# Attention with 128-wide key windows: two triangular score spans merged into one square per head and split again on GpSimd

## Chip, cores and metric

The kernel runs on one core of a Trainium2 chip. The metric is the device time of one execution in microseconds (us). The engines are TensorE (PE; its weight loads are shown as PEld), VectorE (DVE), ScalarE (ACT), GpSimd (POOL) and SyncE (SP), which here only issues DMAs.

## What is computed

Sliding-window attention with four sink keys, over 2 batches, 8 heads, 768 positions and head width 64; its output goes through two mixture-of-experts layers (8 experts, 512 to 1024 to 512). The change touches only the attention.

```python
scores = scale * np.matmul(q, k.transpose(0, 1, 3, 2))
is_sink = pos[None, :] < int(n_sink)              # 4 keys
rel = pos[:, None] - pos[None, :]
in_window = (rel >= 0) & (rel < int(window))      # 128 keys
scores = np.where(is_sink | in_window, scores, -1e9)
a = np.exp(scores - np.max(scores, axis=-1, keepdims=True))
a = a / (np.sum(a, axis=-1, keepdims=True) + 1e-09)
return np.matmul(a, v)
```

## The kernel before

**Tiling.** Queries are taken in 6 blocks of 128. Heads go in pairs, so a block has 8 pairs: j = 0 to 3 of batch 0, j = 4 to 7 of batch 1. The four pairs of one batch in one block are called a unit here. The running number of a pair is g = 8i + j. A block has a kind: 0 for block 0, 1 for block 1, 2 for blocks 2 to 5. In kind 2 a query block sees the key block before it (the keys above the diagonal), its own key block (on and below the diagonal) and the 4 sink keys: 260 columns of scores per head, in that order.

**One pair.** TensorE makes the scores of the two heads (`scores`, L811) into PSUM. VectorE (`mask_scores`, L1877) adds the mask, turns the sign and keeps the row minimum, in one instruction per head, from PSUM to SBUF. ScalarE (`exps`, L1505) makes the exponentials and their row sums. TensorE turns the probabilities, one 128x128 transpose per head and key block, four in kind 2 (`transposes`, L823). ScalarE copies them out of PSUM into pT (`pt_copy`, L1515). TensorE multiplies them with v, four products in kind 2 (`values`, L839), into the PSUM bank O. All this is fp32; an fp32 product shows as two instructions, a transpose as one.

**Sinks.** Per unit, GpSimd copies the sink columns of the probabilities of all 8 heads into one tile (`pack_sinks`, L591), TensorE turns it (L850), ScalarE copies it, VectorE makes the low part of its split into high and low (`sink_lows`, L1904), and TensorE adds the sink product to O (`sink_values`, L854). Then `normalize` (L1896) scales O with the row sums, and `x_transposes` (L862), a copy to xT (L1528) and `x_logits` (L870) make the router's logits.

**Order.** Every engine has its order written out by hand in a `block_steps`. TensorE in step j: scores of pair j+2, transposes of pair j, at j = 3 and 7 the sink transpose, values of pair j-1, and for the unit before: at pair 0 the sink product, at pair 1 the x transposes, at pair 2 the logits. VectorE in step j: the mask group of pair j+2; at pair 0 `sink_lows` and `normalize` of the unit before; at pair 2 its logits copy. ScalarE in step j: `pt_copy` of pair j, `exps` of pair j+2. PSUM scores, negs, PT and pT all have two buffers by j % 2.

**Work between.** In blocks 2 and 3 ScalarE makes the high part (L1492, at pair 0) and VectorE the low part (L1867, at pair 1) of four 128x2048 chunks of the first expert's weights, one per unit. In block 5 the routing of the first 9 tiles runs in between: TensorE's `early_ranks` and `early_codes`, a chain of small VectorE instructions, and at its end two indirect gathers on GpSimd (L606) which wait for `early_src_ready`. TensorE waits for the same semaphore at j = 5. GpSimd's last sink copy is queued behind the gathers. After the last unit TensorE turns the gathered rows (L906) and the first expert starts at about 132 us.

**GpSimd before.** At the start it builds the masks and zeroes foreign heads in v_sink with `affine_select` (L539, L580, L583); in the attention it has only the sink copies and the gathers.

Of the kernel before, what the change touches and what calls it, by code (L numbers as in the profile page):

```python
# [7 lines left out]
BF16 = mybir.dt.bfloat16  # L8
I32 = mybir.dt.int32
ALU = mybir.AluOpType  # L10
ACT = mybir.ActivationFunctionType
# [8 lines left out]
COPIES = P // (HEADS * SINK)  # L20
WIN = 2 * P + SINK
PAIRS = HEADS // 2
D = HEADS * HD
# [45 lines left out]
def build(nc, qT, kW, v, w_gate, w_noise, noise, w1a, w2a, modality, w_gate2, bias2, w1b, w2b, out):  # L69
    ctx = ExitStack()  # L70
    with ctx:
# [19 lines left out]
        with ExitStack() as early:  # L91
            def sb_early(name, shape, dt=F32):
                return early.enter_context(nc.sbuf_tensor(name, shape, dt))

            sb_early("first_expert_room", [P, 2 * WCOLS])
            k_sb = sb_early("k_sb", [P, BATCH, PAIRS, WIN])
            v_sb = sb_early("v_sb", [P, TILES, D])
            negs = sb_early("negs", [P, 2, 2, WIN])
            probs = sb_early("probs", [P, BATCH, HEADS, WIN])
            sink_p = sb_early("sink_p", [P, BATCH, COPIES, HEADS * SINK])  # L100
            pT = sb_early("pT", [P, 2, 4 * P])
            masks = sb_early("masks", [P, 3, WIN])

# [191 lines left out]
        zero_ready = sem("zero_ready"); zeroed = sem("zeroed")  # L295
        small_in = sem("small_in"); wg_in = sem("wg_in"); noise_in = sem("noise_in"); noise_ready = sem("noise_ready"); q_zeroed = sem("q_zeroed")
        v_early = [sem(f"v_early{b}") for b in range(BATCH)]; ones_ready = sem("ones_ready"); v_late = sem("v_late"); vs_in = sem("vs_in"); vs_masked = sem("vs_masked"); vs_parted = sem("vs_parted")
        qk_in = [sem(f"qk_in{b}") for b in range(BATCH)]
        scores_ready = sem("scores_ready")
        masked = sem("masked")  # L300
        probs_ready = sem("probs_ready")
        pt_ready = sem("pt_ready"); pt_copied = sem("pt_copied"); pv_done = sem("pv_done")
        sink_packed = sem("sink_packed"); sink_t = sem("sink_t"); sink_copied = sem("sink_copied"); sink_low = sem("sink_low")
        sink_done = sem("sink_done")
# [232 lines left out]
        def _(pool):  # L537
# [18 lines left out]

            select(masks[:, 2, 0:P], -1, -1, [[1, P]], MASKED, masks_ready)
            select(masks[:, 2, P:2 * P], 0, 1, [[-1, P]], MASKED, masks_ready)
            pool.memset(rows[:, 5, :], 0.0).then_inc(zero_ready, 1)
# [26 lines left out]
            def pack_sinks(i, b):  # L586

                gated(pool, "pool", probs_ready, i * 16 + (8 * b + 8))
                if not isinstance(i, int):
                    gated(pool, "pool", sink_t, i * 2 + (b - 5))  # L590
                pool.tensor_copy(sink_p[:, b].rearrange("p n (h s) -> p n h s", h=HEADS),  # L591
                                 spread(probs[:, b, :, 2 * P:WIN], 1, COPIES)).then_inc(sink_packed, 1)

            for i in range(2, BLOCKS - 1):
                for b in range(BATCH):
                    pack_sinks(i, b)
                if i == 2:
                    pool.wait_ge(noise_in, 16)
                    pool.tensor_copy(noise_sb.rearrange("p (i b) e -> p i b e", b=BATCH),
                                     noise_tokens.rearrange("p (b i) e -> p i b e", b=BATCH)).then_inc(noise_ready, 1)  # L600
            pack_sinks(BLOCKS - 1, 0)
            pool.wait_ge(early_src_ready, 1)
            for b in range(BATCH):
                pool.wait_ge(x_stored[b], 16 * ((EARLY + 1 - b) // 2))
            for k in range(EARLY_SUBS):
                pool.indirect_dma_start(out=x_rows[:, 2 + k], out_offset=None, in_=x_dram[0][0:EARLY * P, :],  # L606
                                        in_offset=bass.IndirectOffsetOnAxis(ap=early_src[:, k:k + 1], axis=0)
                                        ).then_inc(gathered1[k], 16)
            pack_sinks(BLOCKS - 1, 1)

# [187 lines left out]
        def _(pe):  # L798
# [15 lines left out]
            def transposes(i, j, kind):  # L814
                b, pair, g = j // PAIRS, j % PAIRS, i * 8 + j
                pe.wait_ge(probs_ready, g * 2 + 2)
                if kind > 0 or j >= 2:
                    pe.wait_ge(pt_copied, g - 1)
                nb = 1 if kind == 0 else 2
                for h in range(2):  # L820
                    for k in range(nb):
                        c = (h * nb + k) * P
                        mm = pe.transpose(PT[:, j % 2, c:c + P], probs[:, b, 2 * pair + h, k * P:(k + 1) * P], ident[:])  # L823
                mm.then_inc(pt_ready, 1)

            def values(i, j, kind):
                b, pair, g, u = j // PAIRS, j % PAIRS, i * 8 + j, i * 2 + j // PAIRS
                pe.wait_ge(pt_copied, g + 1)
                if kind == 0 and pair == 0:
# [110 lines left out]

            pe.wait_ge(ones_ready, 1)
            keep_clock_up(REST_START)
            pe.wait_ge(q_zeroed, 2)
            scores(0, 0, 0)
# [536 lines left out]
        def _(act):  # L1481
# [12 lines left out]
            def span(kind):  # L1494
                return (P, 2 * P, WIN)[kind]

            def exps(i, j, kind):
                b, pair, g = j // PAIRS, j % PAIRS, i * 8 + j
                if pair == 0 and (kind > 0):

                    act.wait_ge(pt_ready, i * 8 + (4 * b - 4))
                    act.wait_ge(x_ready, i * 2 + (b - 1))
                for h in range(2):
                    act.wait_ge(masked, g * 2 + (h + 1))
                    act.activation(probs[:, b, 2 * pair + h, 0:span(kind)], negs[:, j % 2, h, 0:span(kind)], ACT.Exp,  # L1505
                                   bias=negmax[:, j % 2, h:h + 1], scale=-1.0,
                                   accum_out=rowsum[:, b, 2 * pair + h:2 * pair + h + 1]).then_inc(probs_ready, 1)

            def pt_copy(i, j, kind):
                g = i * 8 + j  # L1510
                act.wait_ge(pt_ready, g + 1)
                if kind > 0 or j >= 2:
                    act.wait_ge(pv_done, g - 1)
                n = 2 * P if kind == 0 else 4 * P
                act.activation(pT[:, j % 2, 0:n], PT[:, j % 2, 0:n], ACT.Copy).then_inc(pt_copied, 1)  # L1515
# [331 lines left out]
        def _(dve):  # L1847
# [22 lines left out]
            def mask_scores(i, j, kind):  # L1870
# [3 lines left out]
                if kind > 0 or j >= 2:  # L1874
                    gated(dve, "dve", probs_ready, g * 2 - 2)
                for h in range(2):
                    dve.tensor_tensor_reduce(out=negs[:, j % 2, h, 0:n], in0=S[:, j % 2, h, 0:n], in1=masks[:, kind, 0:n],  # L1877
                                             scale=-SCALE, scalar=HUGE, op0=ALU.add, op1=ALU.min,
                                             accum_out=negmax[:, j % 2, h:h + 1]).then_inc(masked, 1)
# [123 lines left out]

            dve.memset(ones_bf[:], 1.0).then_inc(ones_ready, 1)
            for h in range(2):
                dve.memset(q_sb[(1 - h) * HD:(2 - h) * HD, :, :, h, :], 0.0).then_inc(q_zeroed, 1)
            dve.wait_ge(masks_ready, 6)
            mask_scores(0, 0, 0)
# [602 lines left out]
```

## Time and profile before

| | |
|---|---|
| median of 3 runs | 667.56 us (663.25 to 669.09) |
| span of the profiled execution | 658.6 us |
| TensorE busy | 637.9 us (97%) |
| VectorE, ScalarE, GpSimd busy | 328.8, 280.0, 185.5 us |
| share of TensorE in the chain that ended last | 87% |
| attention with kind 2 blocks | about 41 to 131 us |
| granted TensorE clock | full in all slices |

The span runs from the first to the last instruction of one profiled execution; the median is over other executions of the same program and includes what lies around the span. Durations below come from the profiled execution. Busy times of TensorE's matmuls overlap each other, so the distance between starts tells more than a duration.

### The profile page before, as it was taken

What the parts mean: (1) busy time and instruction counts of PE and PEld (TensorE: products, weight loads), DVE (VectorE), ACT (ScalarE), POOL (GpSimd) and SP (SyncE); (2) the same over time, 40 slices, a digit from 0 to 9 for tenths busy, and PEclk for the clock granted to TensorE, in tenths of its full rate; (3) what the DMA queues carried; (4) which work ended last, traced back from release to release, by engine and by line L of the source; (5) the groups of instructions that cost most, each with busy time, mean ns of one, the idle gap of its engine ahead of it and who ended that gap; (6) DMA issues with size and microseconds to landing.
All of it is one profiled execution on the core that took longest, in us unless ns stands there. A gap on an engine that the chain in (4) does not pass through costs nothing.

```text
span 658.6 us, 11248 instructions
## 1 busy us (share of the span) xinstructions
PE 637.9 (97%) x3890; PEld 580.8 (88%) x3891; DVE 328.8 (50%) x691; ACT 280.0 (43%) x538; POOL 185.5 (28%) x199
## 2 busy tenths in 40 slices
PE   7999999898999999999999999999998999999997
PEld 6989999898999999999999999998777788888886
DVE  4466745587564726437164462556776612452211
ACT  5767866542353425244242433233633522442220
POOL 2501100125444351614516151300452121122111
PEclk9999999999999999999999999999999999999999
DMA  7867822173575564635646350350737911001000
GB/s 214 286 233 236 301 86 81 66 257 72 181 191 165 158 190 148 156 101 128 189 144 178 103 113 2 49 191 2 268 70 267 339 60 37 32 21 49 33 32 27
DMA packets 51090, 89.85 MB, mean 136 GB/s; under 512 B 7919, under 2 KB 14063, under 8 KB 51040
## 3 DMA queue, kind: packets, MB, share of 16 engines
q1 hardware_dynamic: 41872, 69.21, 30.8%
q0 software_dynamic: 9168, 19.97, 13.5%
q8 instruction: 31, 0.51, 0.3%
q14 instruction: 19, 0.16, 0.1%
HBM read 73.13 MB, written 17.02 MB: 137 GB/s over the span
## 4 chain that ended last, share of the span: by engine, by line
PE 87%; DMA 4%; DVE 3%; issue 2%; ACT 2%; SPq 1%; POOL 0%; another core or an unknown queue 0%; DVEq 0%; POOLq 0%; ACTq 0%
PE banks L1007 7%; PE banks L1006 7%; PE banks L1009 7%; PE banks L1067 6%; PE banks L1068 6%; PE banks L1086 6%; PE banks L811 5%; PE banks L839 5%; PE banks L1388 3%; PE banks L1358 3%; PE banks L1353 3%; PE banks L1384 3%; PE banks L1385 3%; PE banks L1354 3%; PE banks L823 2%
## 5 line engine op out<-in xcount | busy, mean ns | idle before, releaser
L1867 DVE TENSOR_TENSOR split<-stage,split 128x2048 fp32r<-128x2048 f32 x32 | 73.3, 2290 | 41.2 <-ACT split L1492 41.1
L1006 PE MATMUL banks<-xTs,split 128*128 128x416 f32 (+1 forms) x256 | 88.6, 350 | 0.4 <-issue 0.4
L1007 PE MATMUL banks<-xTs,split 128*128 128x416 f32 (+1 forms) x256 | 86.4, 342 | 0.0
L655 POOL DMA_INDIRECT x_moe<-rows,dst_idx x25 | 49.3, 1971 | 112.8 <-DVE rows L2320 111.9
L1067 PE MATMUL banks<-hTs,split 128*128 128x416 f32 x224 | 79.9, 357 | 0.0
L1068 PE MATMUL banks<-hTs,split 128*128 128x416 f32 x224 | 78.5, 350 | 0.0
L1627 ACT ACTIVATE hTs<-banks 128x416 fp32r<-128x416 f32 x56 | 29.0, 518 | 81.5 <-PE banks L1009 81.5
L1492 ACT ACTIVATE split<-stage 128x2048 fp32r<-128x2048 f32 x32 | 61.0, 1908 | 0.7 <-DMA stage<-w1a 0.7
L1009 PE MATMUL banks<-xTs,split 128*128 128x416 f32 (+1 forms) x256 | 56.2, 340 | 0.0
L1877 DVE CUSTOM_DVE_ANT_0 negs<-banks,masks 128x260 f32<-128x260 f32 (+2 forms) x96 | 35.0, 402 | 35.8 <-PE banks L811 34.6
L811 PE MATMUL banks<-k_sb,q_sb 128*128 128x260 f32 (+2 forms) x192 | 49.6, 384 | 3.3 <-DMA k_sb<-k_w 1.9
L2030 DVE SCALAR_TENSOR_TENSOR hTs<-banks,hTs 128x416 fp32r<-128x416 f32 x56 | 32.8, 586 | 38.9 <-ACT hTs L1627 37.4
L1505 ACT ACTIVATE probs<-negs,negmax 128x260 f32<-128x260 f32 (+2 forms) x96 | 46.1, 484 | 7.9 <-DVE negmax L1877 7.8
L1006 PEld LDWEIGHTS banks<-xTs,split 128*128 128x128 f32 x256 | 48.1, 188 | 1.0 <-issue 0.7
L2292 DVE TENSOR_TENSOR xTs<-banks,xTs 128x512 fp32r<-128x512 f32 (+1 forms) x28 | 16.4, 590 | 65.3 <-ACT xTs L1596 41.6
L1007 PEld LDWEIGHTS banks<-xTs,split 128*128 128x128 f32 x256 | 48.2, 188 | 0.3
L1086 PE MATMUL banks<-hTs,split 128*128 128x416 f32 x224 | 48.0, 356 | 0.0
L753 POOL DMA_INDIRECT out<-rows,dst x14 | 14.3, 1018 | 119.6 <-DVE rows L2473 104.4
L1353 PE MATMUL banks<-split,xTs 128*128 (+1 forms) x112 | 45.1, 402 | 1.9 <-ACT xTs L1738 0.9
L1009 PEld LDWEIGHTS banks<-xTs,split 128*128 128x128 f32 x256 | 46.3, 188 | 0.4
L839 PE MATMUL banks<-v_sb,pT 128*128 128x64 f32 x352 | 44.9, 269 | 0.4 <-DVE rows L1896 0.4
L839 PEld LDWEIGHTS banks<-v_sb,pT 128*128 128x128 f32 x352 | 43.0, 192 | 1.0 <-issue 0.6
(378 smaller groups left out, 1285.0 us busy)
## 6 DMA issues: line engine op xcount, KB each, us to landing
stage<-w1a SPq DMA_DIRECT2D x16, 1024.0 KB
stage<-w2a SPq DMA_DIRECT2D x16, 1024.0 KB
k_sb<-k_w SPq DMA_DIRECT2D x12, 520.0 KB, 4.4
raw<-w1b SPq DMA_DIRECT2D x4, 1024.0 KB
raw<-w2b SPq DMA_DIRECT2D x4, 1024.0 KB
q_sb<-q_t SPq DMA_DIRECT2D x24, 128.0 KB, 3.5
x_attention<-rows SPq DMA_DIRECT2D x12, 256.0 KB, 5.8
split<-x_moe SPq DMA_DIRECT2D x12, 256.0 KB, 3.5
```

The source lines that it names most:

```text
L655: pool.indirect_dma_start(out=x_dram[1], out_offset=rows_at(dst_idx[0], early_dst, e, k), in_=y_lines(e, k), in_offset=None, compute_op=AL ...
L811: mm = pe.matmul(S[:, j % 2, h, 0:n], q_sb[:, b, pair, h, :], k_sb[:, b, pair, 0:n], start=True, stop=True)
L839: mm = pe.matmul(O[:, hd * HD:(hd + 1) * HD], pT[:, j % 2, c:c + P], v_sb[:, bass.ds(vblock, 1), hd * HD:(hd + 1) * HD].rearrange("p a d - ...
L1006: pe.matmul(psum, piece(slot, 0, o + c * FH), xTs[:, 0, c, 0:cols], start=(c == 0), stop=False)
L1007: pe.matmul(psum, piece(slot, 1, o + c * FH), xTs[:, 0, c, 0:cols], start=False, stop=False)
L1009: mm = pe.matmul(psum, piece(slot, 0, o + c * FH), xTs[:, 1, c, 0:cols], start=False, stop=(c == DC - 1))
L1067: pe.matmul(psum, piece(e % 2, 0, o), hTs[:, 0, c, 0:cols], start=(c == 0), stop=False)
L1068: pe.matmul(psum, piece(e % 2, 1, o), hTs[:, 0, c, 0:cols], start=False, stop=False)
L1086: mm = pe.matmul(psum, piece(e % 2, 0, DC * F + c * D + d * P), hTs[:, 1, c, 0:cols], start=False, stop=(c == FC - 1))
L1353: pe.matmul(psH[:, half, :], xTs2[:, 0, c, :], weights(slot, 0, o), start=(c == 0), stop=False)
L1492: act.activation(split_chunk(e % 2, 0, c), staged_chunk(e % 2, c), ACT.Copy).then_inc(high_done[c], 1)
L1867: dve.tensor_tensor(split_chunk(e % 2, 1, c), staged_chunk(e % 2, c), split_chunk(e % 2, 0, c).bitcast(F32), ALU.subtract).then_inc(low_do ...
```

## The change

In kind 2, after the scores, VectorE copies the upper triangle of the earlier key block's scores (where `before` is 1, column above row) over the own key block's: `copy_predicated`, PSUM to PSUM, both heads at once. The 128 columns that result, with the 4 sink columns, are 132 (PACKED); no mask is needed. The mask instruction and the exponentials work on 132 columns. TensorE turns one square per head, ScalarE copies the two turned squares into `turned` (2x128 columns). GpSimd writes pT from it: two `affine_select` over 2x128 columns, one for each key block, each zeroing the other triangle. `values` is as before, four products, but waits for the GpSimd semaphore `sides`. On GpSimd the splits stand in the order: pair 0, pair 1, sink copy, pair 2, pair 3 of each unit; in block 5: pairs 0, 1, sink copy, pairs 2 to 5, sink copy, pair 6, then the two gathers, then pair 7. Two mask selects at the start become one memset; three semaphores are merged into one.

```diff
-            masks = sb_early("masks", [P, 3, WIN])
+            masks = sb_early("masks", [P, 2, WIN])
+            no_mask = sb_early("no_mask", [P, PACKED])
+            turned = sb_early("turned", [P, 2, 2, P])
...
-            select(masks[:, 2, 0:P], -1, -1, [[1, P]], MASKED, masks_ready)
-            select(masks[:, 2, P:2 * P], 0, 1, [[-1, P]], MASKED, masks_ready)
+            pool.memset(no_mask[:], 0.0).then_inc(masks_ready, 1)
...
-                                 spread(probs[:, b, :, 2 * P:WIN], 1, COPIES)).then_inc(sink_packed, 1)
+                                 spread(probs[:, b, :, P:PACKED], 1, COPIES)).then_inc(sink_packed, 1)
+
+            def split_sides(i, j):
+
+                g, n = i * 8 + j, (i - 2) * 8 + j
+                pool.wait_ge(pt_copied, g + 1)
+                pool.wait_ge(pv_done, g - 1)
+                sides_of = pT[:, j % 2, :].rearrange("p (h k n) -> p k h n", h=2, k=2)
+                for k, base, step in ((0, -1, -1), (1, 0, 1)):
+                    pool.affine_select(out=sides_of[:, k], in_=turned[:, j % 2], compare_op=ALU.is_ge, fill=0.0, base=base,
+                                       pattern=[[0, 2], [step, P]], channel_multiplier=-step).then_inc(sides, 1)
 
             for i in range(2, BLOCKS - 1):
                 for b in range(BATCH):
+                    split_sides(i, b * PAIRS)
+                    split_sides(i, b * PAIRS + 1)
                     pack_sinks(i, b)
+                    split_sides(i, b * PAIRS + 2)
+                    split_sides(i, b * PAIRS + 3)
...
+            split_sides(BLOCKS - 1, 0)
+            split_sides(BLOCKS - 1, 1)
             pack_sinks(BLOCKS - 1, 0)
+            for j in range(2, 6):
+                split_sides(BLOCKS - 1, j)
+            pack_sinks(BLOCKS - 1, 1)
+            split_sides(BLOCKS - 1, 6)
             pool.wait_ge(early_src_ready, 1)
...
-            pack_sinks(BLOCKS - 1, 1)
+            split_sides(BLOCKS - 1, 7)
...
-                nb = 1 if kind == 0 else 2
+                nb = 2 if kind == 1 else 1
...
-                pe.wait_ge(pt_copied, g + 1)
+                if kind < 2:
+                    pe.wait_ge(pt_copied, g + 1)
+                else:
+                    pe.wait_ge(sides, 2 * (g - 16) + 2)
...
+            def kept(kind):
+                return PACKED if kind == 2 else span(kind)
...
-                    act.activation(probs[:, b, 2 * pair + h, 0:span(kind)], negs[:, j % 2, h, 0:span(kind)], ACT.Exp,
+                    act.activation(probs[:, b, 2 * pair + h, 0:kept(kind)], negs[:, j % 2, h, 0:kept(kind)], ACT.Exp,
...
+                if kind == 2:
+                    if g >= 18:
+                        act.wait_ge(sides, 2 * (g - 16) - 2)
+                    act.activation(turned[:, j % 2].rearrange("p h n -> p (h n)"), PT[:, j % 2, 0:2 * P], ACT.Copy).then_inc(pt_copied, 1)
+                    return
...
+                if kind == 2:
+                    link(dve.copy_predicated(S[:, j % 2, :, P:2 * P], spread(before[:].bitcast(U16), 1, 2), S[:, j % 2, :, 0:P]))
                 for h in range(2):
+                    if kind == 2:
+                        dve.tensor_tensor_reduce(out=negs[:, j % 2, h, 0:PACKED], in0=S[:, j % 2, h, P:WIN], in1=no_mask[:],
+                                                 scale=-SCALE, scalar=HUGE, op0=ALU.add, op1=ALU.min,
+                                                 accum_out=negmax[:, j % 2, h:h + 1]).then_inc(masked, 1)
+                        continue
```

## Rows read from the trace of the kernel before

**Rows 1.** Busy time by engine, one stretch: us, count, clock, DMA share, GB/s
```profile
41.00:131.00 90.00, 86.89 (x655) 80.01 (x655) 51.79 (x192) 62.92 (x179) 7.30 (x11) 1.00 0.52 172
```

**Rows 2.** Timeline of TensorE, block 4: start us, us, engine, line, operation, tiles
```profile
85.49 0.60 PE L823 MATMUL banks<-ident,probs 128*128 128x128 f32 x4
85.92 1.00 PE L839 MATMUL banks<-v_sb,pT 128*128 128x64 f32 x8
86.86 0.50 PE L854 MATMUL banks<-v_sink,sinkT 128*128 128x512 f32 x1
...
91.10 1.00 PE L839 MATMUL banks<-v_sb,pT 128*128 128x64 f32 x8
...
91.94 1.02 PE L870 MATMUL banks<-wg,xT 128*128 128x16 f32 x8
...
93.77 0.60 PE L823 MATMUL banks<-ident,probs 128*128 128x128 f32 x4
...
97.45 0.50 PE L854 MATMUL banks<-v_sink,sinkT 128*128 128x512 f32 x1
```

**Rows 3.** Timeline of VectorE in the same unit
```profile
85.69 0.43 DVE L1877 CUSTOM_DVE_ANT_0 negs<-banks,masks 128x260 f32<-128x260 f32 x1 [1.53 <-PE banks L811]
...
86.51 0.29 DVE L1904 TENSOR_TENSOR sinkT<-banks,sinkT 64x128 fp32r<-64x128 f32 x1
...
88.27 0.43 DVE L1877 CUSTOM_DVE_ANT_0 negs<-banks,masks 128x260 f32<-128x260 f32 x1
```

**Rows 4.** Timeline of VectorE and ScalarE in block 0, where spans are 128 wide
```profile
7.58 0.29 DVE L1877 CUSTOM_DVE_ANT_0 negs<-banks,masks 128x128 f32<-128x128 f32 x1 [4.16 <-PE banks L811]
...
7.91 0.40 ACT L1505 ACTIVATE probs<-negs,negmax 128x128 f32<-128x128 f32 x1 [5.84 <-DVE negmax L1877]
```

**Rows 5.** All instructions of line 1515: duration ns min/median/max, first and last start, forms
```profile
L1515 ACT ACTIVATE pT<-banks x48: 365/597/599, 9.8 to 126.8; 128x512 f32<-128x512 f32 x40, 128x256 f32<-128x256 f32 x8
```

**Rows 6.** Timeline of GpSimd: selects of two widths
```profile
2.04 0.28 POOL L539 TENSOR_SCALAR_AFFINE_SELECT ident<-ident 128x128 f32<-128x128 f32 x1
...
22.80 1.14 POOL L580 TENSOR_SCALAR_AFFINE_SELECT rows<-rows 32x1024 f32<-32x1024 f32 x1 [17.14 <-DMA rows<-v_rows]
```

**Rows 7.** Timeline around two weight chunks in block 2, and a sink copy elsewhere
```profile
47.53 2.29 DVE L1867 TENSOR_TENSOR split<-stage,split 128x2048 fp32r<-128x2048 f32 x1 [1.69 <-ACT split L1492]
...
48.04 1.10 PE L839 MATMUL banks<-v_sb,pT 128*128 128x64 f32 x8
...
49.51 1.06 PE L870 MATMUL banks<-wg,xT 128*128 128x16 f32 x8 [0.36 <-ACT xT L1528]
...
55.82 1.90 ACT L1492 ACTIVATE split<-stage 128x2048 fp32r<-128x2048 f32 x1
...
57.62 0.58 ACT L1515 ACTIVATE pT<-banks 128x512 f32<-128x512 f32 x1
57.75 2.29 DVE L1867 TENSOR_TENSOR split<-stage,split 128x2048 fp32r<-128x2048 f32 x1 [0.49 <-ACT split L1492]
...
59.24 0.95 POOL L591 COPY sink_p<-probs 128x128 f32<-128x128 f32 x1 [9.27 <-ACT probs L1505]
...
90.34 0.29 POOL L591 COPY sink_p<-probs 128x128 f32<-128x128 f32 x1 [8.96 <-ACT probs L1505]
```

**Rows 8.** Timeline of the last block: sink product, gathers, pairs 6 and 7
```profile
120.15 0.50 PE L854 MATMUL banks<-v_sink,sinkT 128*128 128x512 f32 x1 [0.74 <-DVE sinkT L1904]
...
123.76 1.16 POOL L606 DMA_INDIRECT rows<-x_attention,early_src  x1 [11.93 <-DVEq L1965]
...
124.01 0.60 PE L823 MATMUL banks<-ident,probs 128*128 128x128 f32 x4
...
124.70 0.59 ACT L1515 ACTIVATE pT<-banks 128x512 f32<-128x512 f32 x1
...
126.19 0.31 POOL L591 COPY sink_p<-probs 128x128 f32<-128x128 f32 x1
...
126.78 1.90 PE L839 MATMUL banks<-v_sb,pT 128*128 128x64 f32 x16
```

More of the change, by code:

```diff
@@ L9 @@
 I32 = mybir.dt.int32
+U16 = mybir.dt.uint16
 ALU = mybir.AluOpType
@@ L21 @@
 WIN = 2 * P + SINK
+PACKED = P + SINK
 PAIRS = HEADS // 2
@@ L295, in build @@
         zero_ready = sem("zero_ready"); zeroed = sem("zeroed")
-        small_in = sem("small_in"); wg_in = sem("wg_in"); noise_in = sem("noise_in"); noise_ready = sem("noise_ready"); q_zeroed = sem("q_zeroed")
-        v_early = [sem(f"v_early{b}") for b in range(BATCH)]; ones_ready = sem("ones_ready"); v_late = sem("v_late"); vs_in = sem("vs_in"); vs_masked = sem("vs_masked"); vs_parted = sem("vs_parted")
+        small_in = sem("small_in"); wg_in = sem("wg_in"); noise_in = sem("noise_in"); noise_ready = sem("noise_ready");
+        v_early = [sem(f"v_early{b}") for b in range(BATCH)]; set_ready = sem("set_ready"); v_late = sem("v_late"); vs_in = sem("vs_in"); vs_masked = sem("vs_masked"); vs_parted = sem("vs_parted")
         qk_in = [sem(f"qk_in{b}") for b in range(BATCH)]
@@ L302, in build @@
         pt_ready = sem("pt_ready"); pt_copied = sem("pt_copied"); pv_done = sem("pv_done")
+        sides = sem("sides")
         sink_packed = sem("sink_packed"); sink_t = sem("sink_t"); sink_copied = sem("sink_copied"); sink_low = sem("sink_low")
@@ L939, in block_steps @@
                         x_logits(pi, pb)
-            pe.wait_ge(ones_ready, 1)
+            pe.wait_ge(set_ready, 1)
             keep_clock_up(REST_START)
-            pe.wait_ge(q_zeroed, 2)
+            pe.wait_ge(set_ready, 3)
             scores(0, 0, 0)
@@ L2002, in block_steps @@
                         sink_values_low(2 * j - 11)
-            dve.memset(ones_bf[:], 1.0).then_inc(ones_ready, 1)
+            dve.memset(ones_bf[:], 1.0).then_inc(set_ready, 1)
             for h in range(2):
-                dve.memset(q_sb[(1 - h) * HD:(2 - h) * HD, :, :, h, :], 0.0).then_inc(q_zeroed, 1)
-            dve.wait_ge(masks_ready, 6)
+                dve.memset(q_sb[(1 - h) * HD:(2 - h) * HD, :, :, h, :], 0.0).then_inc(set_ready, 1)
+            dve.wait_ge(masks_ready, 5)
             mask_scores(0, 0, 0)
```

## Prediction

> **What bounds the kernel now.** I read the per-engine busy time of the attention's second part first: in the 90 us from 41 to 131 us TensorE is busy for 86.9, VectorE 51.8, ScalarE 62.9, GpSimd 7.3, at full granted clock [rows 1]. TensorE sets the end of this stretch. Then the timeline of TensorE for one unit (four head pairs, between two sink products): 86.86 to 97.45, 10.59 us [rows 2]. There are eight such units in the blocks with kind 2. In a round TensorE issues scores of pair j+2, the four transposes of pair j (85.49 to 85.92, 0.43 us) and the values products of pair j-1 (0.84 us, 91.10 to 91.94) [rows 2]. Mostly they follow without a gap. One spot is not free: the sink product starts 0.94 after the values products before it (85.92 to 86.86), so 0.10 of a wait [rows 2], and VectorE shows for what: the mask group starts at 85.69, the sink low part at 86.51 for 0.29, and TensorE goes on 0.06 after its end [rows 3].
>
> I name times by the sink product, s: VectorE's next mask group starts at s+1.41 [rows 3], the values products of pair 1 at s+4.24 (91.10) [rows 2].
>
> **Part 1, two transposes fewer per pair.** 0.43/4 = 0.108 us each, two of four go: 0.215 per pair, 32 pairs: -6.9 us, if TensorE stays the bound. This is all that the change can bring; the shorter ScalarE instructions lie beside TensorE.
>
> **Part 2, VectorE.** Each pair gets one copy_predicated of 2x128 columns, PSUM to PSUM. No row has one. The nearest, the mask instruction, reads PSUM too and takes 0.43 for 260 columns [rows 3]; I take 0.42. Bounds: 0.29, the 128-column form [rows 4], and 0.84, two passes. It is linked, so 0.06 for the release. Back come the two mask instructions, now 132 wide: 0.29 against 0.43 [rows 3, 4], 0.28 for the two. Net +0.20 a pair on VectorE, which has room as a whole (51.8 of 90) but not ahead of the sink low part: that ends 0.20 later while TensorE comes 0.215 earlier. Each such place costs a further wait of 0.41; six of them are plain (the sink products from block 2's second unit to block 5's first): +2.5 us. Other waiters on VectorE have slack: the exponentials of pair j+2 are wanted two rounds later. Once, at the entry to block 2, TensorE waits for a VectorE low part of v_sink queued behind such a mask group: +0.2.
>
> **Part 3, ScalarE.** Exponentials of 132 columns take about 0.40 [rows 4]; the copy out of PSUM 0.37, the smallest of its group, for 256 columns [rows 5]. Both shrink; nothing waits for ScalarE except where said below.
>
> **Part 4, GpSimd on the path.** Values now wait for two selects. A select of 128 columns takes 0.28, one of 1024 takes 1.14 [rows 6]: 0.96 ns a column, so 0.41 for 256; 0.8 for two (bounds 0.28 and 0.82 each, the second if the two-head pattern costs double). The 1.14 us ones ran beside VectorE instructions that read PSUM and were not stretched. The narrowest window is pair 3's: transposes at 93.77, its values 0.93 ahead of the sink product at 97.45, 96.52 [rows 2]: 2.75, less 0.43 for the shortened groups: 2.32. Needed from the transposes' start: 0.38 to their end, copy 0.37, selects 0.8, and three releases of 0.06: 1.73. It fits with 0.6 to spare, so in plain rounds the selects are hidden by the values and scores products. Without that cover they would cost about 1.2 a pair.
>
> It doesn't fit in blocks 2 and 3, where four weight chunks are split: ScalarE's high part, then VectorE's low part, 2.29 us with two SBUF operands. GpSimd's sink copy of 128x128 takes 0.29 alone (90.34), but 0.95 when it starts at 59.24, inside the low part of 57.75 to 60.04, and it ends 0.15 after it [rows 7]. So GpSimd stood still until VectorE had ended. The sink copies of all four chunk units show 0.94 or 0.95. Now a whole pair's values hang on such an instruction.
> In the changed kernel let the mask group ahead of the sink low part start at m. Copy and release take 0.48, two mask instructions 0.22 each to the next start, 0.10 for the last one's read, low part and release 0.35: s = m+1.37. The exponentials start at m+0.48+0.33, so at s-0.56, and two take 0.9: s+0.34. The high part follows for 1.90 (55.82) to s+2.24; the copy of pair 1 starts as it ends (57.62, 0.13 before the low part) [rows 7], so at about s+2.15, and ends at s+2.52: a select can start at s+2.58. VectorE's next mask group goes from s+1.41 to s+2.4, and the low part starts there: 0.18 ahead. It ends at s+4.69; first select 0.27 later, second 0.37 on, TensorE at s+5.38. TensorE would be there at 4.24 - 0.43 = s+3.81. A stall of 1.57, in three units: +4.7 us.
> In the first chunk unit the chunk comes late. The low part starts at 47.53 and ends at 49.82 [rows 7]; the copy, which starts 0.13 before it as above, ends 0.24 after its start. Selects end at 50.46, values at 50.5 instead of 48.04; the logits product behind them already waited 0.63 (49.51 against 48.04 + 0.84) [rows 7] and will not any more. Counting also the saved transposes as in part 1 and the 0.2 at the entry, the kernel is 1.6 behind at the unit's end, so this stall is worth +2.3 net.
> The Trainium skill ("SBUF — State Buffer", section "Who interferes with whom") says that a VectorE instruction with two SBUF inputs and a GpSimd one that reads SBUF lock each other out for the whole instruction, whichever began first. The trace agrees in its 0.95 against 0.29; by the page's rule the order at s+2.4 and s+2.58 decides, which is the second rival below. The skill's "GPSIMD Engine Reference" (section 4.1) speaks against elementwise work there for two inputs and calls one input roughly line rate; the 0.96 ns a column agrees with the latter.
>
> **Part 5, the last block.** Its first half gives transposes back at the usual rate. Its second sink product (120.15) is held by a VectorE chain that begins with TensorE's early ranks [rows 8]: two mask groups lie in it, +0.4, and TensorE's own saving of two pairs, 0.43, runs into the same wait: +0.8. Then the queue of GpSimd: the split of pair 6 is put before the two gathers, that of pair 7 behind them. The gathers start at 123.76 now, when their indices come, and the two take 2.43 (to the sink copy at 126.19) [rows 8]. Transposes of pair 6 start at 124.01, their copy at 124.70 behind that of xT [rows 8]; it ends 125.07, the split 125.9, gathers 128.35, split of pair 7 129.15, values of pair 7 at 129.2. Before: 126.78 + 0.84 = 127.62. So 1.6 later, with 0.43 of savings swallowed: +2.0. The gathered rows, 2.1 later too, are wanted only after the sink product that follows; I count nothing for them.
>
> **Sum.** -6.9 + 2.5 + 0.2 + 4.7 + 2.3 + 0.8 + 2.0 = +5.6 us. After 131 us everything starts from the attention's end and TensorE stays the bound, so the shift is kept. The profiled span is 658.6, it becomes 664.2. The median of the runs, 667.56, is 9.0 above the span (another execution, and what lies around it); with that, 673.2.
>
> **Rivals.**
> 1. The forecast, slower by 5.6: 0.50. Its own range is 670 to 677.
> 2. GpSimd wins the race in three chunk units: both selects go ahead of the low part, which waits 0.8 unseen. For it: only 0.18 us separates them, and a copy_predicated over 0.6 turns it. Against: one select ahead and one behind gains nothing. -4.7: 668.5. Chance 0.15.
> 3. Not slower: selects and low parts don't exclude each other (for a select, the trace shows only copies stretched). Then also the first chunk unit costs just the late copy: a further -1.8, together 666.7, no change. It decides from the moment a select runs its 0.41 inside a 2.29 us low part. Chance 0.15. Should the sink wait and the tail also cost nothing, the floor is 667.6 - 6.9 = 660.7.
> 4. copy_predicated takes two passes, 0.84: each of the six sink waits and the entry grows by 0.42, +3: 676.2. Chance 0.12. The windows for exponentials hold even so.
> 5. Selects of 0.82: pair 3 needs 2.5 of its 2.32, 0.2 in eight units; 0.7 more in each chunk unit and in the tail: +5: 678. Against it the 1.14 us row. Chance 0.08.
>
> **Numbers.** Predicted 673. The range goes from 665.5 (rival 3 and a little) to 678 (rival 5). 1% is 6.7 us, about what a measurement of this kernel can tell from no change. Faster by over 1% (below 660.9) needs the floor: 0.04. Slower by over 1% (above 674.2) holds rivals 4, 5 and a third of the forecast: 0.38. The rest, 0.58, is within.
>
> **What would show it.** Transposes per pair 0.22. Sink product 0.4 to 0.5 after the values before it. In blocks 2 and 3, a select with 2 us of duration or a gap, ending 0.3 after the low part, and TensorE idle or late by 1.6 there: wrong if the selects show 0.41 inside the low part. Unit length in block 4: 10.59 - 0.86 + 0.41 = 10.14. Values of pair 7 some 0.8 after the second gather's end. Wrong altogether if plain rounds wait for GpSimd.

## Result and the profile after

| | before | after |
|---|---|---|
| median | 668.33 us (4 runs) | 681.11 us (4 runs, 678.79 to 684.19) |
| ratio | | 1.0238 (95% interval 1.0182 to 1.0294) |
| span of the profiled execution | 658.6 us | 678.7 us |
| mean granted TensorE clock in it | 1.000 | 0.971 |
| start of the first expert in it | 132.06 us | 148.02 us |

The change costs 12.8 us by the medians. 16.0 of the 20.1 us between the two profiled spans have gone by when the first expert starts. Medians in this document are over all executions; the ratios and their intervals leave out those that took over 1.5% longer than the fastest of their kernel.

The page of the changed kernel, parts 2 and 5. PEclk is the granted clock in tenths, by slices of 17 us; before, it was 9 (full) in all slices.

```profile
PE   7979989899899999999999999999999899999997
...
POOL 2523333323726253351614424120154122112111
PEclk8997889959899999999999999999999999999999
...
L866 PE MATMUL banks<-v_sb,pT 128*128 128x64 f32 x352 | 49.4, 286 | 8.0 <-POOL pT L605 7.5
...
L605 POOL TENSOR_SCALAR_AFFINE_SELECT pT<-turned 128x256 f32<-128x256 f32 x64 | 32.5, 529 | 69.6 <-ACT turned L1545 69.6
```

The values products (L866, L839 before) now wait 7.5 us for GpSimd: 2.88, 1.24, 1.23 and 1.23 us in the four units with a weight chunk and 0.95 before the last pair. The selects (L605) take 529 ns in the mean. And the clock is low in several slices, which the prediction did not have. The timeline of block 4, one plain unit, which answers to [rows 2, 3]:

```profile
97.42 0.38 PE L847 MATMUL banks<-ident,probs 128*128 128x128 f32 x2
97.62 0.43 DVE L1912 COPY_PREDICATED banks<-before,banks 128x256 f32<-128x256 uint16 x1 [1.94 <-PE banks L835]
97.64 1.00 PE L866 MATMUL banks<-v_sb,pT 128*128 128x64 f32 x8
...
98.29 0.77 POOL L605 TENSOR_SCALAR_AFFINE_SELECT pT<-turned 128x256 f32<-128x256 f32 x2 [1.95 <-ACT turned L1545]
...
98.63 0.29 DVE L1946 TENSOR_TENSOR sinkT<-banks,sinkT 64x128 fp32r<-64x128 f32 x1
...
98.98 0.50 PE L881 MATMUL banks<-v_sink,sinkT 128*128 128x512 f32 x1 [0.34 <-DVE sinkT L1946]
...
109.20 0.50 PE L881 MATMUL banks<-v_sink,sinkT 128*128 128x512 f32 x1 [0.34 <-DVE sinkT L1946]
```

From transposes to values it is 0.22, not 0.43. copy_predicated takes 0.43, a pair of selects 0.77. The sink product starts 1.34 after the values, 0.34 of it a wait for VectorE's low part, which now comes 1.01 after the first VectorE instruction of the group (0.82 before). The unit takes 10.22 us, 10.59 before.

The second chunk unit, which answers to [rows 7]:

```profile
60.52 0.50 PE L881 MATMUL banks<-v_sink,sinkT 128*128 128x512 f32 x1 [0.34 <-DVE sinkT L1946]
...
62.55 0.36 ACT L1545 ACTIVATE turned<-banks 128x256 f32<-128x256 f32 x1
...
62.83 2.29 DVE L1902 TENSOR_TENSOR split<-stage,split 128x2048 fp32r<-128x2048 f32 x1
...
62.98 2.77 POOL L605 TENSOR_SCALAR_AFFINE_SELECT pT<-turned 128x256 f32<-128x256 f32 x2 [2.38 <-ACT turned L1545]
...
64.18 0.38 PE L847 MATMUL banks<-ident,probs 128*128 128x128 f32 x2
...
65.80 1.10 PE L866 MATMUL banks<-v_sb,pT 128*128 128x64 f32 x8 [1.24 <-POOL pT L605]
```

The low part starts 0.15 before the selects. They take 2.77 together and not 0.77, ending 0.63 after the low part, and the values products come 5.28 after the sink product.

The tail, which answers to [rows 8]; 134.68 is where TensorE has the signal for the gathers:

```profile
134.68 0.65 PE L889 MATMUL banks<-ident,rows 128*128 128x128 f32 x4 [0.51 <-DVEq L2007]
...
136.32 0.77 POOL L605 TENSOR_SCALAR_AFFINE_SELECT pT<-turned 128x256 f32<-128x256 f32 x2 [1.40 <-ACT turned L1545]
...
137.28 1.16 POOL L630 DMA_INDIRECT rows<-x_attention,early_src  x1 [0.19 <-issue]
...
138.74 0.96 POOL L630 DMA_INDIRECT rows<-x_attention,early_src  x1 [0.31 <-issue]
...
139.70 0.79 POOL L605 TENSOR_SCALAR_AFFINE_SELECT pT<-turned 128x256 f32<-128x256 f32 x2
...
140.54 1.97 PE L866 MATMUL banks<-v_sb,pT 128*128 128x64 f32 x8 [0.95 <-POOL pT L605]
```

And the clock: busy times by engine in four stretches of the changed kernel. The third number from the end is the granted clock, as a share of 2.4 GHz; 0.50 is 1.2 GHz.

```profile
51.00:60.00 9.00, 9.00 (x45) 8.17 (x44) 1.93 (x10) 2.52 (x12) 1.63 (x5) 0.62 0.41 123
79.00:84.00 5.00, 5.00 (x24) 4.38 (x24) 1.12 (x6) 1.32 (x6) 0.77 (x2) 0.66 0.79 239
93.00:97.00 4.00, 4.00 (x18) 3.46 (x18) 1.00 (x6) 1.32 (x6) 0.77 (x2) 0.60 0.00 0
137.00:152.00 15.00, 13.37 (x66) 12.38 (x66) 5.71 (x20) 2.81 (x7) 2.99 (x5) 0.54 0.32 100
```

Three of the four lie right behind values products that came late for GpSimd (50.78, 77.51 and 90.89 us). TensorE is busy all the time there, for most of it at half clock: 45 instructions in 9 us of the first stretch, and four scores instructions take 2.08 us at 79.46 and not 1.04 as at 75.02. The fourth lasts from 137.2 to 150.9 us.

Not every low stretch lies in or behind the changed part. The same trace has one from 7.5 to 11 us, in block 0, which cost nothing that block 2 sees (it starts at 41.92, 41.70 before), one from 178.3 to 181.5 and one between 485 and 495 us. The last two, and the end of the fourth above, belong to the 4.1 us by which the part behind the start of the first expert is longer than before.

### The profile page after: what moved, and what is told of

It reads as the page before. It is cut to its first block, busy times and chain, and to the rows that moved or that the text cites. A ratio compares the mean times of both kernels' runs of the same rounds, so it can differ in the third digit from the quotient of the medians.

```text
span 678.7 us, 11243 instructions
## 1 busy us (share of the span) xinstructions
PE 647.6 (95%) x3826; PEld 587.1 (87%) x3827; DVE 334.3 (49%) x723; ACT 269.8 (40%) x538; POOL 214.6 (32%) x262
## 4 chain that ended last, share of the span: by engine, by line
PE 86%; DVE 4%; issue 3%; ACT 3%; DMA 2%; POOL 2%; SPq 1%; DVEq 0%; another core or an unknown queue 0%; POOLq 0%; ACTq 0%
PE banks L1033 7%; PE banks L1034 7%; PE banks L1036 7%; PE banks L1094 6%; PE banks L1095 6%; PE banks L1113 6%; PE banks L835 5%; PE banks L1380 4%; PE banks L1385 4%; PE banks L866 4%; PE banks L1415 4%; PE banks L1381 4%; PE banks L1411 3%; PE banks L1412 3%; PE banks L1026 2%
## 5 line engine op out<-in xcount | busy, mean ns | idle before, releaser
L866 PE MATMUL banks<-v_sb,pT 128*128 128x64 f32 x352 | 49.4, 286 | 8.0 <-POOL pT L605 7.5
L835 PE MATMUL banks<-k_sb,q_sb 128*128 128x260 f32 (+2 forms) x192 | 52.5, 401 | 3.8 <-DMA k_sb<-k_w 1.8
L866 PEld LDWEIGHTS banks<-v_sb,pT 128*128 128x128 f32 x352 | 47.1, 207 | 9.9 <-POOL pT L605 8.7
L605 POOL TENSOR_SCALAR_AFFINE_SELECT pT<-turned 128x256 f32<-128x256 f32 x64 | 32.5, 529 | 69.6 <-ACT turned L1545 69.6
L1033 PEld LDWEIGHTS banks<-xTs,split 128*128 128x128 f32 x256 | 48.9, 191 | 1.1 <-issue 0.8
L1034 PEld LDWEIGHTS banks<-xTs,split 128*128 128x128 f32 x256 | 48.8, 191 | 0.3
L1036 PEld LDWEIGHTS banks<-xTs,split 128*128 128x128 f32 x256 | 46.7, 190 | 0.4
L1535 ACT ACTIVATE probs<-negs,negmax 128x132 f32<-128x132 f32 (+2 forms) x96 | 39.4, 412 | 14.9 <-DVE negmax L1915 9.5
```

What stands on the lines that cost most here:

```text
L835: mm = pe.matmul(S[:, j % 2, h, 0:n], q_sb[:, b, pair, h, :], k_sb[:, b, pair, 0:n], start=True, stop=True)
L866: mm = pe.matmul(O[:, hd * HD:(hd + 1) * HD], pT[:, j % 2, c:c + P], v_sb[:, bass.ds(vblock, 1), hd * HD:(hd + 1) * HD].rearrange("p a d - ...
L1033: pe.matmul(psum, piece(slot, 0, o + c * FH), xTs[:, 0, c, 0:cols], start=(c == 0), stop=False)
L1034: pe.matmul(psum, piece(slot, 1, o + c * FH), xTs[:, 0, c, 0:cols], start=False, stop=False)
L1036: mm = pe.matmul(psum, piece(slot, 0, o + c * FH), xTs[:, 1, c, 0:cols], start=False, stop=(c == DC - 1))
```

## Experiments

Theory A: GpSimd's selects stand still while VectorE runs an instruction with two SBUF operands. The waits of TensorE that follow are about as large as forecast, and they also bring its clock down to 1.2 GHz for some microseconds each time, which was not forecast. Rivals: GpSimd is late because VectorE and ScalarE are busy, whatever they read; or the waits alone are larger than forecast and the clock costs nothing.

Medians of the kernel before differ a little from one set of runs to the next (666.19, 667.53, 666.29), so each result below stands beside that of the kernel before from its own set. "Clock" is the median of the runs' mean granted clocks.

### e1: the long VectorE instruction with one SBUF operand

```diff
+                if e == 0:
...
+                        dve.tensor_reduce(split_chunk(0, 1, c).rearrange("p (k n) -> p k n", n=P),
+                                          spread(no_mask[:, 0:P], 1, CHUNK // P).unsqueeze(3), AX.X, ALU.add).then_inc(low_done[c], 1)
+                    return
                 dve.tensor_tensor(split_chunk(e % 2, 1, c), staged_chunk(e % 2, c),
                                   split_chunk(e % 2, 0, c).bitcast(F32), ALU.subtract).then_inc(low_done[c], 1)
```

> The changed kernel, with the four VectorE low parts of the first expert in blocks 2 and 3 (128x2048, two SBUF operands) replaced by a VectorE reduction over a trailing axis of one, of the same 2048 columns, that reads one SBUF operand of zeros. It leaves out the low part of the first expert's weights; the work after it is the same. Theory A (GpSimd stands still while VectorE holds two SBUF operands): the eight pair-1 selects there take 0.41 us and not up to 2.4, the values products of pair 1 no longer come 1.5 us late in three units, TensorE's clock doesn't fall there; the tail's clock fall stays. Time 12 us below the changed kernel if the clock is part of the price, 669 us; 6.5 below, 674, if only the waits count. Rival B (GpSimd is late because VectorE or ScalarE is busy, whatever they read): no change, 681.

Measured: 667.68 us against 666.19 (ratio 1.0025, 0.9996 to 1.0054), clock 0.986 against 0.991. That is 13 us below the changed kernel. Its timeline at the same place:

```profile
61.22 2.28 DVE L1904 TENSOR_REDUCE split<-no_mask 128x2048 fp32r<-128x2048 f32 x1
61.37 0.77 POOL L605 TENSOR_SCALAR_AFFINE_SELECT pT<-turned 128x256 f32<-128x256 f32 x2 [2.38 <-ACT turned L1545]
62.14 0.29 POOL L595 COPY sink_p<-probs 128x128 f32<-128x128 f32 x1
62.79 1.00 PE L866 MATMUL banks<-v_sb,pT 128*128 128x64 f32 x8
```

VectorE is busy for 2.28 us, starts 0.15 before the selects as before, and they take their 0.77. From this sink product to the next it is 10.21 us, as in a plain unit. So it isn't that VectorE is busy; rival B falls. The edit changes the operation too, from a subtraction to a reduction. That it is the operands and not the kind of operation is seen elsewhere: in block 4 of the changed kernel (above) the sink low part, also a subtraction but with one operand in PSUM, runs from 98.63 to 98.92 inside the two selects of 98.29 to 99.06, and takes its 0.29 and they their 0.77. Most of the loss hangs on four instructions: 1.5 us above the kernel before are left of 12.8.

The tail's clock still fell (131.2 to 144.9 us), as expected. The first chunk unit was not quite as expected. The two waits for GpSimd that are left:

```profile
50.81 1.10 PE L866 MATMUL banks<-v_sb,pT 128*128 128x64 f32 x8 [0.81 <-POOL pT L605]
...
131.96 1.97 PE L866 MATMUL banks<-v_sb,pT 128*128 128x64 f32 x8 [1.87 <-POOL pT L605]
```

In the first chunk unit the copy out of PSUM is still late behind ScalarE's high part, TensorE waits 0.81 us, and the clock is at half from 52.8 to 56.4. The expectation had no fall there.

### e2: the same waits, but TensorE not idle in them

```diff
+            def fill(products):
+                for _ in range(products):
+                    pe.matmul(O[:, 0:2 * P], ones_bf[:], no_mask[:, 0:P].bitcast(BF16), start=False, stop=False,
+                              skip_group_check=True)
...
+                if kind == 2 and i < 4 and pair == 1:
+                    fill(24 if g == 17 else 14)
+                if i == BLOCKS - 1 and j == 7:
+                    fill(19)
```

> The changed kernel with extra TensorE products that add zeros (256 columns, bf16, 0.107 us each at full clock) in front of the values products that wait for GpSimd: 24 in block 2's first unit, 14 in each of the other three chunk units, 19 before the last pair. The stalls keep their length, TensorE only isn't idle in them. Theory A (idle time lowers the clock to 1.2 GHz, and that is the part of the loss that the prediction did not have): mean granted clock back to 0.99 or more, time 6 to 8 us below the changed kernel, about 674. Rival C (the clock's low stretches have nothing to do with the stalls, or cost nothing as TensorE would wait anyway): time as the changed kernel, 681, or a little above.

Measured: 671.52 us against 666.19 (ratio 1.011, 1.0052 to 1.0169), clock 0.992 against 0.991. The selects are held just as long:

```profile
61.49 2.76 POOL L605 TENSOR_SCALAR_AFFINE_SELECT pT<-turned 128x256 f32<-128x256 f32 x2 [2.39 <-ACT turned L1554]
...
62.91 1.69 PE L852 MATMUL banks<-no_mask,ones_bf 128*128 128x256 bf16 x14
...
64.44 1.00 PE L875 MATMUL banks<-v_sb,pT 128*128 128x64 f32 x8
```

The same four stretches in this kernel's trace (its stages lie some us elsewhere) have clock 1.00; the first and the last:

```profile
51.00:60.00 9.00, 8.66 (x67) 7.92 (x65) 4.38 (x21) 4.24 (x16) 3.54 (x9) 1.00 0.59 183
...
137.00:152.00 15.00, 14.31 (x138) 13.74 (x137) 11.31 (x40) 4.28 (x10) 0.23 (x1) 1.00 0.73 266
```

This separates the two parts of the loss. With the clock of the kernel before, the waits cost 5.3 us by the medians (671.52 - 666.19); the ratio's interval leaves room for 3.5 to 11.3. The clock accounts for the rest of the change's loss: 7.5 us by the differences to the kernel before (12.8 - 5.3), 9.6 between the two medians. The traces say the same without the spread of the medians: from the start of block 2 to the first expert the changed kernel takes 106.1 us (41.92 to 148.02), this one 96.1 (44.27 to 140.32). The waits are as long in both (this unit takes 11.74 here and 11.71 there), and none of the low stretches elsewhere lie in that part, so 10.0 us are the clock's. Theory A holds, rival C falls.

### e3 and e4: two waits of the prediction taken away alone

e3, on VectorE:

```diff
+                    if pair == 0 and (kind > 0 or b > 0):
+                        if not isinstance(prev[0], int) or prev[0] > 1:
+                            sink_lows(*prev)
                     if j < 6:
                         mask_scores(i, j + 2, kind)
...
-                            sink_lows(*prev)
```

> The changed kernel with one order turned round on VectorE: at pair 0 the sink low part goes ahead of the mask group. Theory: the wait of TensorE ahead of the sink product (0.5 us in the changed kernel's block 4) goes, a unit of block 4 takes 9.8 us and not 10.22, together 3 us below the changed kernel: 678. Rival: the next wait stands right behind it (normalize or the mask group later by 0.35), and the unit stays at 10.2.

Measured: 678.17 against 666.19 (ratio 1.0207, 1.0149 to 1.0265), clock 0.976. In its block 4 the sink products start at 99.11 and 108.77 without a wait: 9.66 a unit. So in block 4 the wait is gone and no other took its place, 0.56 a unit. In a chunk unit another did: TensorE comes earlier to values that are held all the same.

```profile
91.56 1.10 PE L866 MATMUL banks<-v_sb,pT 128*128 128x64 f32 x8 [1.64 <-POOL pT L605]
```

That wait was 1.23 in the changed kernel (at 90.89). A chunk unit without a fall of the clock in it, from 61.11 to 72.67, takes 11.56 us for 11.71, so only 0.15 is left of the gain there. In the whole time the order shows as 2.9 us less than the changed kernel, or 0.8 less when each is taken against the kernel before; the clock's falls spread the runs by more than this.

e4, on GpSimd in block 5:

```diff
-            split_sides(BLOCKS - 1, 6)
             pool.wait_ge(early_src_ready, 1)
...
                                         ).then_inc(gathered1[k], 16)
-            split_sides(BLOCKS - 1, 7)
+                split_sides(BLOCKS - 1, 6 + k)
```

> The changed kernel with GpSimd's order in block 5 changed: first gather, split of pair 6, second gather, split of pair 7. Theory A: the values of pair 7 come 1.3 us earlier against the signal for the gathers (5.86 us after it in the changed kernel, 4.5 then). If that is enough to keep the clock up in the tail, where 14 us ran at half, 5 us or more come back: 675; if the clock falls all the same, 1.3: 680. Rival: the gathers' rows, not the splits, are what the tail waits for: no change.

Measured: 677.75 against 666.19 (ratio 1.0192, 1.0135 to 1.025), clock 0.980. TensorE has the signal at 135.72 and the last values start at 140.46: 4.74 after it, 5.86 in the changed kernel, so 1.1 earlier. The clock fell in the tail all the same, later and for a shorter time (141.2 to 144.9 us, 137.2 to 150.9 in the changed kernel). 677.75 lies between theory A's two numbers, 675 and 680: 3.4 us below the changed kernel, or 1.2 when each is taken against the kernel before. The runs don't say which. The rival, no change, isn't excluded by the times, but the values did come earlier.

### e5 to e7: the change without its waits

e5 cuts the chunk parts in four, each of 512 columns: `high_piece` on ScalarE, `low_piece1` on VectorE:

```diff
-                    if pair == 0 and b < len(chunks):
-                        first_layer_high(0, chunks[b])
+                    if b < len(chunks):
+                        high_piece(chunks[b], pair)
...
-                    if pair == 1 and b < len(chunks):
-                        first_layer_low(0, chunks[b])
+                    if pair > 0 and b < len(chunks):
+                        low_piece1(chunks[b], pair - 1)
+                    if pair == 0 and i in (2, 3, 4) and (i, b) not in ((2, 0), (4, 1)):
+                        low_piece1(2 * (i - 2) + b - 1, 3)
```

> The changed kernel with each chunk's high and low part cut in four pieces of 512 columns: ScalarE's high pieces at pairs 0 to 3, VectorE's low pieces one pair later each. All work is done, in the same places but 0.69 us at a time. Theory A (the whole-instruction hold is what hurts): a select waits at most about 0.7 us, which the narrowest window (0.6 us of room) nearly covers; no values products come 1.5 us late, the clock stays but for the tail; time as with the one-operand kernel, 668 to 670. Rival: a hold is paid in parts, the same sum: four pieces delay four pairs by 0.4 to 0.5 each, time 675 or above.

Measured: 668.05 against 667.53 (ratio 0.998, 0.9936 to 1.0023), clock 0.983. All selects of this kernel, with least, median and longest duration in ns:

```profile
L605 POOL TENSOR_SCALAR_AFFINE_SELECT pT<-turned x64: 396/406/851, 44.6 to 128.5; 128x256 f32<-128x256 f32 x64
```

The longest is 0.85, 2.41 in the changed kernel. No values product of a chunk unit waits for GpSimd any more. The hold shrinks with the instruction and the room in the window takes the rest: theory A. The rival's 675 is not the usual time, but three of the ten executions took 675 to 677 us, at mean clocks of 0.973 to 0.977. The clock is what is left: in the trace it was at half from 43.7 to 47.4 us, which wasn't expected, and from 125.7 to 139.4 in the tail, which was.

e6 adds the orders of e3 and e4.

> Pieces as in e5, with VectorE's sink low part ahead of the mask group (e3) and GpSimd's order first gather, split 6, second gather, split 7 (e4). If the three are independent: e5 less 3.0 and less 3.4, about 662, under the kernel before. If the tail's clock fall comes of the other waits there (TensorE waits for indices, sink part and rows), the tail gives only 1.3 and the time is 664.

Measured: 666.08 against 667.53 (ratio 0.9984, 0.9948 to 1.0019), clock 0.985. That is above both numbers expected, 662 and 664. Its trace shows a new wait, 2.22 us for k_sb at 78.55, and the clock at half from 77.9 to 88.3 us. e7's trace shows the like (below).

e7 takes the last two pairs off GpSimd:

```diff
+                dve.tensor_tensor(both[:, 1], whole, spread(own_side[:], 1, 2), ALU.mult).then_inc(vs_parted, 1)
+                dve.wait_ge(vs_parted, 4 + 2 * (g - 46))
+                dve.tensor_tensor(both[:, 0], whole, both[:, 1], ALU.subtract).then_inc(vs_parted, 1)
```

> Pieces and sink order as in e6; the last two pairs are split by VectorE straight from PSUM (one product with a 0/1 mask of 2x128 columns, one subtraction, 0.9 us together) and not by ScalarE's copy and GpSimd, so GpSimd's gathers start at once as in the kernel before. Theory: the tail is as long as in the kernel before, or 0.4 shorter, the clock falls as seldom as there; the kernel keeps 6 us or more of the 6.9 that the transposes give: 660, against 666 before. Rival: without GpSimd's wait the clock falls in the tail all the same, 664.

Measured: 663.52 against 667.53, but the ratio, 0.9977 (0.9944 to 1.001), doesn't exclude no change; clock 0.991. The first expert starts at 129.60. Instead of 660 it got 663.5. That is the rival's number, but not for the rival's reason: the clock of the tail was full from 97 to 152 us. The trace says where the rest is. TensorE's timeline, and its busy times with the clock as above:

```profile
78.34 2.10 PE L837 MATMUL banks<-k_sb,q_sb 128*128 128x260 f32 x4 [2.61 <-DMA k_sb<-k_w]
```
```profile
73.00:78.00 5.00, 2.73 (x19) 2.23 (x18) 3.03 (x10) 3.45 (x12) 1.45 (x5) 1.00 1.00 237
78.00:82.00 4.00, 3.66 (x15) 3.17 (x16) 0.95 (x5) 1.02 (x4) 0.64 (x2) 0.57 0.44 171
```

A faster attention is early for block 4's k and q, which are still on their way with all DMA engines busy (share 1.00). Weight chunks and zero rows are issued ahead of them. The kernel before got them in time.

### e8 to e10: what the orders are worth without the change

e8 is the kernel before with e3's order. e9 is e7 with the zero rows after block 4's loads, e10 the kernel before with both orders:

```diff
-            zero_rows(8, TILES + 1)
             for i in range(4, BLOCKS):
                 next_block(i)
+                if i == 4:
+                    zero_rows(8, TILES + 1)
```

> The kernel before with only the sink low part ahead of the mask group. TensorE waits there 0.1 us in each of eight units: at most 0.8 us faster, 665.5 against 666.2. If it gives as much as in e3 (3 us), then e3's gain wasn't from the wait that the change had lengthened.

Measured: 665.45 against 667.53 (ratio 0.9955, 0.9909 to 1.0001), clock 0.994. The interval holds none, 0.8 and the 3 of the rival alike, so the time decides nothing. The trace does better: a unit takes 10.46 us (56.29 to 66.75) for 10.59, the 0.13 of the small wait that was there.

> The kernel of e7, with one SyncE order changed: the 1.3 MB of zero rows are written after the k and q loads of block 4 and not before. In e7's trace TensorE waited 2.6 us for k_sb at 78.3 and ran 3.3 us at half clock behind it. Theory: that wait and fall go, 3 to 4 us below e7, about 660. Rival: the loads are late for the weight chunks ahead of them, not for the zero rows: as e7, 663.5.

Measured: 660.81 against 666.29 (ratio 0.9927, 0.9889 to 0.9965), clock 0.992. This one is faster than the kernel before by 0.7%, and no change lies outside the interval. Without the slowest executions the medians are 660.25 and 665.61. The stretch where e7 waited:

```profile
73.00:78.00 5.00, 5.00 (x36) 4.53 (x35) 4.44 (x17) 3.90 (x15) 1.97 (x6) 1.00 0.24 78
78.00:82.00 4.00, 4.00 (x34) 3.77 (x32) 2.54 (x11) 3.17 (x11) 1.18 (x4) 1.00 0.77 235
```

The wait and the fall are gone, so the zero rows were enough to cause them, and the rival (the weight chunks ahead) falls. Sink products start every 9.66 us from 64.76 to 93.73, and the first expert at 127.76, 4.3 earlier than in the kernel before. Counted from the start of block 2 it takes 84.6 us (from 43.21) for 90.4. There is still a fall in this trace's tail, 128.2 to 131.5 us, and one from 158.6 to 165.7.

> The kernel before with both orders of e9 (sink low part first, zero rows late) and none of the change: what the orders are worth without the change. Theory: 0.8 us for the sink order, nothing for the loads, which came in time there: 666. Then e9 less e10 is what the change is worth with its waits taken away, 5 to 6 us. If e10 is at 662 or below, the orders and not the shorter TensorE work made e9 fast.

Measured: 664.96 against 666.29 (ratio 0.997, 0.9929 to 1.0011), clock 0.994. So of e9's 5.5 us about 1.3 are the orders' by the medians, and 4.2 (e10 less e9) are left for the rest, for 5 to 6 expected. The traces put the orders higher: from the start of block 2 to the first expert e10 takes 88.2 us (43.40 to 131.61), 2.1 less than the kernel before, and e9 3.7 less than e10. The rest isn't the shorter TensorE work alone. It holds also the chunk parts in pieces and the last two splits on VectorE, and neither was run without the change, so what they are worth by themselves is not shown.

## Why the prediction was wrong

The direction was right: slower. The size was not: +5.6 us were forecast with a range up to 678, and it is 681.1, with +12.8. By its steps:

- **Two transposes fewer**: right. 0.215 a pair, units of block 4 from 10.59 to 10.22 with the sink wait, 9.66 without it (e3), where 10.59 - 0.86 - 0.10 = 9.63 was to be had.
- **VectorE ahead of the sink product**: right. copy_predicated 0.43 for 0.42, low part 0.19 later for 0.20, unit 10.22 for 10.14. Rival 4 (two passes) is out. The entry to block 2 waits 1.58 for 1.38, the 0.2 that was counted.
- **Selects hidden in plain rounds**: right, 0.77 a pair for 0.8, and no values product of a plain round waits for GpSimd. Rival 5 is out.
- **Selects held by the low part**: right in mechanism and size. Values 5.28 after the sink product for 5.38; the low part won by 0.15 for 0.18. In e2, at full clock, a chunk unit takes 11.74, 1.52 above a plain one, for 1.57, and the first one is 1.4 behind the kernel before (14.76 for 13.36) for 1.6. e1 shows the cause. Rivals 2 and 3 are out.
- **The last block**: right. The wait ahead of its second sink product is 1.50 for 0.74, where 0.8 more was expected. Values of pair 7 come 0.84 after the second gather's end. Against TensorE's signal for the gathers they come 1.8 us later than before (5.86 after it, and 4.10 before: 123.52 to the prediction's 127.62), for 1.6.
- **Sum of the waits**: +5.6 forecast. e2, which has all of them at full clock, is 5.3 above the kernel before. From the entry of block 2 to the first expert its trace takes 96.1 us (44.27 to 140.32), the kernel before 90.4 (41.70 to 132.06): +5.7.
- **The step that failed** is the one in "Sum": the sum was made at the clock of one execution (full in all slices) and the shift was to be kept. The text priced each stall at its own length and the clock at nothing. But TensorE's idle stretches in the changed kernel (2.88 us before the values at 50.78, 1.2 in the other chunk units, several in a row in the tail) were followed, all but one, by stretches at 1.2 GHz, in which a stage that TensorE bounds takes twice its time. That added 7.5 to 9.6 us by the medians of e2, 10.0 by its trace. Section "What bounds" read the full clock and did not ask what the change's own idle time would do to it. It should have been a term, and a rival in its own right.
- **The 9.0 us between span and median** were taken as what lies around the span and another execution. Of the 71 later executions of the kernel before, time less span is 2.2 us in the median. The rest goes with the clock: that kernel's mean clock was between 0.986 and 0.999 in them, the profiled one had 1.000. Its executions with a clock under 0.990 have a median of 669.4 us (24), those from 0.990 to 0.995 666.3 (32, 0.995 itself not counted in), the rest 664.2 (15). So the spread of 661 to 672 us of the kernel before goes largely with the clock's falls (no run holds the clock fixed to show it), and the trace read here was a lucky one.

The Trainium skill ("TensorE: Matmul & The Clock Gate", section "HAM oscillation — how this bites in real kernels") describes a kernel in which the waits for data between bursts of products bring TensorE down to half its clock each time, and puts a part of its loss down to this. The trace agrees that waits can do so, in the 0.54 to 0.66 of the four stretches above and in e2. It differs in their length: the waits of that kernel are longer than the 1.2 us that were enough here at 77.51 and 90.89. The section would have been a reason to ask about the clock, but not a price for it.

What stays open: which idle stretch brings a fall and which doesn't. 1.24 us at 65.80 had none behind it, 1.23 at 77.51 had one. The kernel before waits 1.38 us at 41.70, 0.74 at 120.15 and 0.51 at 123.52 with no fall in its trace. The changed kernel waits 1.79 us ahead of 177.68 and falls behind it, the kernel before 1.87 ahead of 160.55 and doesn't. The wait of 1.58 at the entry to block 2 had a fall behind it in e5's trace and none in the changed kernel's. In the changed kernel's tail the clock fell at about 137 us, before the values of pair 7 were late. e4 and e2, which in the tail changed only what comes at or after that time, had it later or not at all. So it was not shown to come from a single wait.

## What to carry over

When a change makes GpSimd a link in the chain, look for every VectorE instruction with two SBUF operands that can run at that time, and compare its length with the room: 2.3 us was ruinous, 0.7 was not. Where TensorE is the bound, price a new wait of it at its length plus, perhaps, a stretch at half clock (3.4 to 6.8 us long behind a chunk unit's wait in the changed kernel, about half of it lost), and take the clock of several executions, not of the one that is profiled. A stage made faster meets the next transfer: look at which loads came just in time.

## What the runs showed of the hardware

- A VectorE reduction of 2048 columns with one SBUF operand let two selects run in 0.77 us; a subtraction of the same length with two held them for 2.77, to 0.63 after its own end.
- It goes the other way too: the small VectorE comparison at 127.96 us of the changed kernel, with two SBUF operands, took 0.34 while a select (127.87, 0.40) ran; the same one took 0.17 in the kernel before.
- Products that only add zeros, in bf16, kept the granted clock up in waits (e2: clock 0.992, against 0.975 without them and 0.991 in the kernel before).
- copy_predicated from PSUM to PSUM, 2x128 fp32 columns with a 16-bit mask, takes 0.42 to 0.43 us, as long as the mask instruction of 260 columns, which reads PSUM too.
